# Attention products on two column tiles of 64 instead of four of 32

**Trace summary.** The page is one execution under the profiler, slowest core; times in us unless marked ns, Lnnn a source line. Parts: engine busy times, 40 slices in busy tenths (PEclk is TensorE's granted clock), DMA queues, the critical chain, the costliest instruction groups (busy, mean ns, idle before and its releaser), DMA issues.

```text
span 864.5 us, 21584 instructions
## 1 busy us (share of the span) xinstructions
PE 848.3 (98%) x9400; PEld 821.1 (95%) x9400; DVE 526.6 (61%) x1099; ACT 325.4 (38%) x569; POOL 276.7 (32%) x290
## 2 busy tenths in 40 slices
PE   6999999999999999999999999999999999999997
PEld 5889999999999999999999999999999999999997
DVE  6785829456347437518607507659777857767762
ACT  3453313223123213213303312255465746555732
POOL 2452424424315315404604402320242324233301
PEclk9999999999999999999999999999999999999999
DMA  6941212203103102202201000193576748666720
GB/s 236 367 141 46 67 47 75 85 11 102 48 10 108 51 1 84 84 1 76 74 20 39 2 1 29 34 418 142 193 280 261 306 189 313 245 264 241 311 88 23
DMA packets 24576, 110.53 MB, mean 128 GB/s; under 512 B 3528, under 2 KB 12380, under 8 KB 19618
## 3 DMA queue, kind: packets, MB, share of 16 engines
q1 hardware_dynamic: 20370, 98.12, 31.3%
q0 software_dynamic: 3968, 10.84, 3.3%
q10 hardware_dynamic: 144, 0.20, 0.1%
HBM read 99.69 MB, written 10.83 MB: 128 GB/s over the span
## 4 chain that ended last, share of the span: by engine, by line
PE 83%; DVE 1%; issue 0%; POOL 0%; ACT 0%; POOLq 0%
PE bank L539 29%; PE bank L579 15%; PE bank L1363 15%; PE bank L1320 12%; PE bank L1339 3%; PE bank L423 2%; PE bank L471 1%; PE bank L466 1%; PE bank L1300 1%; PE bank L431 1%; PE bank L452 1%; PE bank L1348 1%; PE bank L489 1%; PE bank L1286 0%; PE bank L1269 0%
## 5 line engine op out<-in xcount | busy, mean ns | idle before, releaser
L539 PE MATMUL bank<-xnt_hi,wgv_hi 128*128 128x384 f32 (+1 forms) x648 | 212.5, 328 | 0.6 <-DVE xnt_lo L774 0.3
L539 PE MATMUL bank<-xnt_hi,wgv_lo 128*128 128x384 f32 (+1 forms) x648 | 206.4, 319 | 0.0
L539 PE MATMUL bank<-xnt_lo,wgv_hi 128*128 128x384 f32 (+1 forms) x648 | 206.2, 318 | 0.0
L948 POOL TENSOR_TENSOR hid_lo<-h,hid_hi 128x384 fp32r<-128x384 f32 (+1 forms) x108 | 104.2, 969 | 284.0 <-ACT hid_hi L662 284.0
L855 DVE TENSOR_TENSOR sig<-bank,sig 128x384 f32<-128x384 f32 (+1 forms) x108 | 54.7, 506 | 168.5 <-ACT sig L666 166.3
L539 PEld LDWEIGHTS bank<-xnt_hi,wgv_hi 128*128 128x128 f32 x648 | 123.0, 190 | 4.2 <-issue 1.2
L539 PEld LDWEIGHTS bank<-xnt_lo,wgv_hi 128*128 128x128 f32 x648 | 123.3, 190 | 0.0
L539 PEld LDWEIGHTS bank<-xnt_hi,wgv_lo 128*128 128x128 f32 x648 | 123.1, 190 | 0.0
L1724 POOL DMA_INDIRECT out<-ey,row_token x31 | 41.8, 1348 | 206.9 <-DVE ey L1644 195.0
L666 ACT ACTIVATE sig<-bank 128x384 f32<-128x384 f32 (+1 forms) x108 | 49.2, 456 | 154.4 <-PE bank L539 154.4
L579 PE MATMUL bank<-wo_hi,hid_hi 128*128 128x400 f32 x288 | 99.8, 346 | 0.4 <-POOL hid_lo L948 0.3
(11 more groups left out here) (210 smaller groups left out, 1568.2 us busy)
## 6 DMA issues: line engine op xcount, KB each, us to landing
w_raw<-w SPq DMA_DIRECT2D x38, 1536.0 KB, 9.7
unit<-qka SPq DMA_DIRECT2D x22, 768.0 KB, 4.3
x_rows<-y SPq DMA_DIRECT2D x24, 192.5 KB, 2.7
vals<-v SPq DMA_DIRECT2D x24, 192.0 KB, 2.4
turned_too<-wo_turned SPq DMA_DIRECT2D x3, 576.0 KB, 10.6
landing<-wg SPq DMA_DIRECT2D x2, 768.0 KB, 10.8
landing<-wv SPq DMA_DIRECT2D x2, 768.0 KB, 11.8
land_d<-wo SPq DMA_DIRECT2D x2, 576.0 KB, 6.4
```

Of the source, the lines that this page charges most:

```text
L539: mm = pe.matmul(gv_bank(k)[w][:, cols], wp[:, w, k, kc, :], xp[:, h, kc, cols], start=(kc == 0 and n == 0), stop=(kc == KC - 1 and n == 2))
L948: pool.tensor_tensor(hidden(hid_lo, i)[:, k, cols], h32[:, k % 2, cols], hidden(hid_hi, i)[:, k, cols].bitcast(F32), ALU.subtract)\
```

**Old kernel.**

| | before |
|---|---|
| median of 3 runs | 867.15 us |
| time of the profiled execution | 866.32 us |
| its span | 864.5 us |
| PE busy | 848.3 us (98%) |
| PEld (weight loads) busy | 821.1 us (95%) |
| DVE busy | 526.6 us (61%) |
| ACT busy | 325.4 us (38%) |
| POOL busy | 276.7 us (32%) |
| mean granted clock of TensorE | 0.995 |
| L471 masked products | 1536 records of each kind |
| L466 state-by-query products | 640 |
| L452 values-by-keys products | 640 |

**Computes.**

```python
for t in range(S):                                   # attention
    state = alpha[:, :, t, :, None] * state + einsum('bhd,bhe->bhde', k[:, :, t], v[:, :, t])
    y[:, :, t] = einsum('bhd,bhde->bhe', q[:, :, t], state)
xn = x / sqrt(mean(x * x) + 1e-6) * rms_g            # gated MLP, x = y as (3072, 384)
x1 = (silu(xn @ w_gate) * (xn @ w_val)) @ w_out
e = argmax(x1 @ w_gate2)                             # mixture of experts
out = p[e] * sigmoid(x1 @ w_output_gate)[e] * (relu(x1 @ w1[e]) @ w2[e])
```

**Patch.** Three loops of `pe_update` and `pe_y` go over two tiles of 64 columns of the array in place of four tiles of 32. The column ranges are those of the stationary operand (keys' dimensions of two heads, or queries), and of the output's partitions. The scores (L423), the router's products and the operands in SBUF are as before.

```diff
         COLUMN_TILES = [slice(TILE * j, TILE * (j + 1)) for j in range(P // TILE)]
+        HALF_TILES = [slice(0, P // 2), slice(P // 2, P)]
...
                 for pr in range(PAIRS):
-                    for d in COLUMN_TILES:
+                    for d in HALF_TILES:
                         h = 2 * pr + d.start // (P // 2)
                         mm = pe.matmul(u_b[d, HD * h:HD * (h + 1)], kt[:, pr, d], values[:, HD * h:HD * (h + 1)],
                                        start=True, stop=True)
...
             for pr in range(PAIRS):
                 if c:
-                    for t in COLUMN_TILES:
+                    for t in HALF_TILES:
                         pe.matmul(to[t, 2 * HD * pr:2 * HD * (pr + 1)], qhat[:, s, pr, t], sprime[:, pr, :],
                                   start=True, stop=False)
                 for half in range(2):
                     h = 2 * pr + half
-                    for t in COLUMN_TILES:
+                    for t in HALF_TILES:
                         mm = pe.matmul(to[t, HD * h:HD * (h + 1)], by[:, half, pr, t],
                                        values[:, HD * h:HD * (h + 1)], start=(c == 0),
                                        stop=(half == 1 or c == 0))
```

**Outcome.** New time over old: 1.0067, so slower.

The changed kernel took 872.56 us (median of 4 runs, 872.27 to 875.38) against 867.71 us before (4 runs, 866.6 to 869.28): ratio 1.0067, 95% interval 1.005 to 1.0084. It is slower, by 4 to 7 us. The profiled execution took 875.38 us, with a span of 873.6 us.

The account below looks back on a forecast made before the run. The prediction took TensorE to be the bound in the first 500 us. Unhidden 64-column loads add 496 x 11 ns = 5.5 us, state-by-query nothing, giving 872.2 us, range 865.2 to 877.5.

Parts of the forecast that it names:

- The bound: First 500 us: TensorE matmuls follow without a gap; every nanosecond in the three products' blocks counts from about 40 us on.
- Nothing to win by fewer records: Three changed products: tiles already run side by side at one stream's pace, about 40 ns; at most 2 ns a set to win.
- The load: Weight load of a tile: 27 ns of columns now, hidden behind 40 ns of stream; 53 ns with 64 columns, not hidden.
- The term that was too small: Masked and values-by-keys products, 48 columns streamed: a pair of 64-column tiles at 53 ns, 11 ns more a set.
- Its upper case: Same sets with the extra 7 ns seen at L519, the router's fold: 9 us slower.
- The sum: After 40 us: 352 sets of masked products and 144 of values-by-keys, 496 x 11 ns = 5.5 us slower.
- The state-by-query product: State-by-query loop: unchanged, as 80 ns of stream hide the load.
- The way to end not slower: 64-column tile's load still hidden or faster than the slope: sets stay at 40 to 42 ns, time 866 us.

**Why the prediction was right, and where it was off.**

The main cause: a tile of 64 columns takes twice as long to load as one of 32, and with only 48 columns streamed the load no longer hides. Each of the three products runs as sets, the records that are side by side on the tiles. A set of four tiles of 32 took 42 ns, paced by its stream of about 40 ns; a pair of tiles of 64 takes 58 ns, the 53 ns of its load and 5 more. That it is the load is shown by two runs: with the same stream and 48 in place of 64 stationary columns, the 16 values-by-keys records went from 0.60 to 0.49 us; with the same 64 stationary columns and 16 in place of 48 streamed, the pair stayed at 58 ns. The time went from 867.71 to 872.56 us.

- **The bound.** The prediction said that TensorE is bound throughout and that every nanosecond in these blocks counts from 40 us on. Right: over a stretch of 356.5 us with 17 of the 24 units (from one unit's scores at 141 us to the MLP's output product behind the last unit, near 500 us) the changed kernel needed 5.54 us more, and the growth of the blocks adds up to 5.8 us.
- **Nothing to win by fewer records.** It said that the four tiles already ran side by side at the pace of one stream, so that halving the records can bring 2 ns a set at most. Right: the kernel's 9400 matmul records became 7992, and none of the three blocks got faster.
- **The load.** It worked out 53 ns for a tile of 64 columns from the durations of two loads (110 ns for 32 columns, 190 ns for 128) and took the pair to be paced by it. The mechanism is right: the load itself lasts 138 ns, 28 more than that of 32 columns where 27 were forecast, and the pace follows the loaded columns, 45 ns for 48 and 58 ns for 64. The Trainium skill, "TensorE: Matmul & The Clock Gate", section on LDWEIGHTS, gives a load as the columns divided by 1.2 in ns, whatever the contraction: an estimate by that page is 27 ns for 32, 40 ns for 48 and 53 ns for 64 columns. The traces agree in the slope: the paces are 32, 45 and 58 ns, each 5 ns above. That the load is per tile and runs beside those of the other tiles follows from the kernel before: four loads of 27 ns would be 107 ns one after another, and a set took 42.
- **The term that was too small.** It put a pair at the bare load, 53 ns, and so each set at 11 ns more. A pair takes 58 ns, so each set costs 16 ns more. Why the pace is 5 ns above the load, no run shows. Its upper case, the load and 7 ns as seen with the router's product of 16 streamed columns, gave 9 us and was too large; the measured pace lies between the two.
- **The sum.** It took 496 sets at 11 ns, 5.5 us. The 17 units have 384 sets and grew by 5.54 us, 14.4 ns a set net; for 496 that is 7.1 us, and the profiled kernel was 7.03 us behind at the end of that stretch.
- **The state-by-query product.** It held this one unchanged, as 80 ns of stream hide 53 ns of load. Right: a masked and a state-by-query stretch together grew from 0.34 to 0.40 us, which is the four masked pairs' 16 ns each.
- **The way to end not slower**, a hidden load of 64 columns, did not come: the 48 streamed columns did not hide it.

That 872.2 us came within 0.4 us of the measured 872.56 us is partly luck. The forecast had 5.5 us of growth, the traces show about 7, and the medians only 4.85. The granted clock differs between runs (kernel before: 864.75 us at 0.999, 869.93 us at 0.991), and pairs of runs with near equal clock lie about 5 to 7 us apart. Against the median of 13 later runs of the kernel before, 868.58 us, the changed kernel is 4.0 us slower.

**What to carry to other kernels.**

Where column tiles ran side by side here, the pace of a set was the longer of one tile's stream (40 ns, pace 42) and one tile's weight load (40 and 53 ns, pace 45 and 58), not the number of instructions. Compare the two before choosing the width: these f32 records stream 0.85 ns a column and load 0.83 to 0.88 ns a column, so a stationary tile wider than the moving operand made the load the limit; narrower tiles side by side did the same work with shorter loads. Only 16, 48 and 96 streamed columns and tiles of 32 and 64 were tried. Load only the columns that are read (this gave back 1.35 of 5.54 us), and keep products that alternate on one tile width. Where two kinds of product alternate, read their paces from a stretch that has only one of them: the border between two groups in a profile can move, as it did here (54 ns a pair by the border, 58 in a row).

**What the runs showed that was not expected.**

- A change of tile width between 32 and 64 columns costs about 0.145 us. With only the state-by-query product on tiles of 64, eight such changes a unit made the kernel take 887.27 us against 868.58 before. A like gap stands where the MLP's full-width matmuls give way to tiles, in both kernels: a state-by-query stretch that comes right behind them takes 0.30 us in place of 0.17 before the change, and 0.32 in place of 0.18 after it. The Trainium skill, "TensorEngine Tiling (Array Packing)", section on key properties, says that changing the tiling mode drains the engine. The run agrees in so far as a gap of 0.145 us stands at each change; the draining itself is not seen. Two lines of the chain of waits before, one right behind the MLP's matmuls and one inside the block:

```profile
492.44 0.30 PE bank L466 x8
...
492.92 0.17 PE bank L466 x8
```

- With the masked products cut into 16 streamed columns on tiles of 32, a block has 192 masked records at 8 ns a record and ran into waits that the profile puts to nothing, 46 us in all and up to 3.0 us at a time. The kernel was slower (946.13 us) than the same work in 96 records at 29 ns on tiles of 64 (921.45 us). Why is open.
- The startup differs from execution to execution: from 13 to 33 us the granted clock was 0.91 in the profiles before and after the change and 1.00 in that with 48 stationary columns, which reached the mark of the unit at 141 us 1.9 us earlier than the kernel before, though its blocks are slower. Small differences are better read between two marks behind it than from the end of the span.
